# Attention and two mixture layers on one core: rows of c and gates written by one DMA, and a slot product moved

**Profiler page.** The page is one execution under the profiler, slowest core; times in us unless marked ns, Lnnn a source line. Parts: engine busy times, 40 slices in busy tenths (PEclk is TensorE's granted clock), DMA queues, the critical chain, the costliest instruction groups (busy, mean ns, idle before and its releaser), DMA issues.

```text
span 393.0 us, 8655 instructions
## 1 busy us (share of the span) xinstructions
PE 363.2 (92%) x2888; PEld 251.7 (64%) x2888; DVE 192.6 (49%) x639; ACT 170.6 (43%) x429; POOL 216.0 (55%) x423
## 2 busy tenths in 40 slices
PE   6899999999997998779699999999999999999990
PEld 5566666666563443346477777877777777777770
DVE  2699988899843011177172362722524426254210
ACT  2566777777441100052263453624525436253310
POOL 3567766666801040200537785868667478766741
PEclk9699999999999999799699999999999999999997
DMA  8987999999799999997477798877869663332432
GB/s 164 241 227 260 243 244 297 250 310 337 290 401 351 393 399 388 398 399 270 135 293 174 200 301 239 227 204 162 239 147 206 203 146 48 41 48 31 57 46 35
DMA packets 74632, 88.85 MB, mean 226 GB/s; under 512 B 44288, under 2 KB 44784, under 8 KB 74592
## 3 DMA queue, kind: packets, MB, share of 16 engines
q1 hardware_dynamic: 67504, 79.85, 61.9%
q0 software_dynamic: 5216, 8.44, 15.4%
q10 hardware_dynamic: 1872, 0.05, 0.3%
HBM read 77.33 MB, written 10.99 MB: 225 GB/s over the span
## 4 chain that ended last, share of the span: by engine, by line
PE 56%; DVE 16%; issue 14%; DMA 10%; ACT 2%; DVEq 1%; POOL 0%; ACTq 0%; POOLq 0%
PE y_bank L1572 26%; PE y_bank L1575 12%; DMA weight_ring<-in_moe_w 6%; PE h_banks L1561 5%; DVE arena L1031 4%; DVE row_sum L1039 4%; DMA slot_rows<-arena 3%; PE bank L1509 2%; PE bank L1261 2%; PE y_bank L1478 2%; DVE row_inv L1053 2%; PE h_banks L1446 2%; PE h_banks L1261 1%; DVE arena L933 1%; DVE arena L1047 1%
## 5 line engine op out<-in xcount | busy, mean ns | idle before, releaser
L1213 DVE SCALAR_TENSOR_TENSOR hT_lo<-h_banks,hT_hi 128x512 fp32r<-128x512 f32 x56 | 38.6, 691 | 111.0 <-ACT hT_hi L866 110.8
L1572 PE MATMUL y_bank<-w_hi,hT_hi 128*128 128x512 f32 x224 | 91.7, 409 | 0.4 <-ACT hT_hi L866 0.4
L1572 PE MATMUL y_bank<-w_lo,hT_hi 128*128 128x512 f32 x224 | 88.4, 395 | 0.0
L866 ACT ACTIVATE hT_hi<-h_banks 128x512 fp32r<-128x512 f32 x56 | 33.4, 598 | 99.8 <-PE y_bank L1575 52.1
L606 POOL TENSOR_TENSOR arena<-arena,row_inv 128x512 f32<-128x512 f32 (+1 forms) x48 | 49.5, 1032 | 29.2 <-DVE row_inv L1053 27.2
L543 POOL TENSOR_TENSOR turn_mark<-turn_mark 128x1 f32<-128x1 f32 x135 | 43.1, 322 | 38.3 <-DMA out_rows<-arena,add_row 12.0
L1575 PE MATMUL y_bank<-w_hi,hT_lo 128*128 128x512 f32 x224 | 59.9, 389 | 0.0
L778 ACT ACTIVATE arena<-arena,neg_max 128x256 f32<-128x256 f32 (+1 forms) x96 | 46.3, 483 | 27.0 <-DVE neg_max L1031 26.0
L701 POOL DMA_INDIRECT out_rows<-arena,add_row x28 | 44.8, 1599 | 14.0 <-issue 13.4
L1572 PEld LDWEIGHTS y_bank<-w_hi,hT_hi 128*128 128x128 f32 x224 | 44.2, 197 | 10.9 <-issue 2.7
L1575 PEld LDWEIGHTS y_bank<-w_hi,hT_lo 128*128 128x128 f32 x224 | 42.2, 188 | 8.9
(11 more groups left out here) (195 smaller groups left out, 499.5 us busy)
## 6 DMA issues: line engine op xcount, KB each, us to landing
weight_ring<-in_moe_w SPq DMA_DIRECT2D x16, 2048.0 KB, 11.8
weight_ring<-in_moe_w SPq DMA_DIRECT2D x22, 1024.0 KB, 5.5
arena<-in_moe_w SPq DMA_DIRECT2D x5, 2048.0 KB, 12.1
arena<-in_q SPq DMA_DIRECT2D x16, 192.0 KB, 6.0
arena<-in_k SPq DMA_DIRECT2D x16, 192.0 KB, 6.0
arena<-in_v SPq DMA_DIRECT2D x8, 384.0 KB, 3.9
out_rows<-zero_row SPq DMA_DIRECT2D x2, 1536.0 KB, 10.5
out_rows<-arena,add_row POOLq DMA_INDIRECT x28, 4.9
```

The source lines that it names most:

```text
L1213: vec.scalar_tensor_tensor(hidden_of(hT_lo, half), h_banks[half][:, :, 0:FR], 0.0, hidden_of(hT_hi, half), ALU.max, ALU.subtract).then_inc ...
L1572: mm(y_of(i), hT_hi[:, n, :], w[e % 2][:, n, :], start=(n == 0 and w is w_hi), stop=False)
```

**Starting point.**

- median of 3 runs: 396.31 us (394.03 to 397.52)
- the profiled execution: 395.51 us, span 393.0 us
- busy: PE 363.2, PEld 251.7, DVE 192.6, ACT 170.6, POOL 216.0 us
- 165 to 175 us: PE busy 8.46 of 10.00, granted clock 0.83, DMA 397 GB/s
- 175 to 186 us: PE busy 9.55 of 11.00, granted clock 1.00, DMA 309 GB/s
- 186 to 193 us: PE busy 3.84 of 7.00, granted clock 0.73, DMA 109 GB/s
- 193 to 230 us: PE busy 37.00 of 37.00, granted clock 0.96, DMA 216 GB/s
- 230 to 390 us: PE busy 152.88 of 160.00, granted clock 0.99, DMA 141 GB/s

**Task.**

```
# soft layer
logits = x @ phi                      # [1536, 32 slots]
d = softmax of logits over tokens;  slot_input = d.T @ x
slot_out[e] = relu(slot_input[e] @ w1[e]) @ w2[e]
c = softmax of logits over slots;   x2 = c @ slot_out
# routed layer, x2 as its input
noisy = x2 @ w_gate + log1p(exp(x2 @ w_noise)) * noise
top2, weights = the two largest experts of each token, softmax of their two values
out[token] = sum over its 2 experts of weight * (relu(x2 @ w1[e]) @ w2[e])
```

**Change tried.** Tokens are laid out so that partition p of group g holds the three neighbouring tokens 3p, 3p+1, 3p+2 instead of p, p+128, p+256. A row of three tokens (3 x 40 values, 480 bytes) is then contiguous in DRAM. c is copied by GpSimd into a tile that has the gates beside it, the gates are added up straight into the same tile, and GpSimd writes both with one DMA; the three DMAs of c (GpSimd) and the three of gates (ScalarE) are gone. The noise is loaded by one DMA instead of three. The second expert's slot products move from after the routing products to between the low parts, and two more dummy products stand before the first transpose of c.

```diff
-        noise_sb = sb("noise_sb", [P, TT, E])
+        noise_sb = sb("noise_sb", [P, NG, TPG, E])
...
         c_tok = view(TT, SLOTS)
+        slot_sb = view(NG, TPG, ROW)
+        gate_w = slot_sb.rearrange("p g t w -> p t g w")[:, :, :, SLOTS:]
...
+        def by_group(a):
+            return a.rearrange("p (t g) x -> p t g x", t=TPG)
...
-                    for t in range(TPG):
-                        sp.dma_start(noise_sb[:, t * NG:(t + 1) * NG, :],
-                                     noise.rearrange("(g t p) e -> t p g e", t=TPG, p=P)[t]).then_inc(small_loaded, 16)
+                    sp.dma_start(noise_sb.rearrange("p g t e -> p g (t e)"),
+                                 noise.rearrange("(g p t) e -> p g (t e)", t=TPG, p=P)).then_inc(small_loaded, 16)
...
-            iota(token_1[:], [[0, 2], [P, TPG], [P * TPG, NG]], 1, 1)
+            iota(token_1[:], [[0, 2], [1, TPG], [TG, NG]], 1, TPG)
...
             pool.wait_ge(c_stored, 1)
-            pool.wait_ge(soft_down_done, E)
-            for t in range(TPG):
-                pool.dma_start(slot_rows.rearrange("(g t p) w -> t p g w", t=TPG, p=P)[t, :, :, 0:SLOTS],
-                               c_tok[:, t * NG:(t + 1) * NG]).then_inc(rows_written, 16)
+            g.tensor_copy(slot_sb.rearrange("p g t w -> p t g w")[:, :, :, 0:SLOTS], by_group(c_tok)).then_inc(rows_made, 1)
 
             pool.wait_ge(weights_known, 1)
             pool.wait_ge(picked_ready, 1)
             g.tensor_tensor(gate_tmp, pick, pair_weight.unsqueeze(3).to_broadcast([P, 2, TT, E]), ALU.mult).then_inc(pairs_weighted, 1)
             pool.wait_ge(pairs_weighted, 1)
-            g.tensor_tensor(gate_w, gate_tmp[:, 0], gate_tmp[:, 1], ALU.add).then_inc(gate_w_ready, 1)
+            g.tensor_tensor(gate_w, by_group(gate_tmp[:, 0]), by_group(gate_tmp[:, 1]), ALU.add).then_inc(gate_w_ready, 1)
+            pool.wait_ge(gate_w_ready, 1)
+            pool.wait_ge(rows_made, 1)
+            pool.dma_start(slot_rows.rearrange("(g p t) w -> p g (t w)", t=TPG, p=P),
+                           slot_sb.rearrange("p g t w -> p g (t w)")).then_inc(rows_written, 16)
...
-            pool.wait_ge(rows_written, 16 * TPG)
-            pool.wait_ge(gates_written, 16 * TPG)
+            pool.wait_ge(rows_written, 16)
             pool.wait_ge(fetch_ready, 1)
...
-            act.wait_ge(gate_w_ready, 1)
-            for t in range(TPG):
-                act.dma_start(slot_rows.rearrange("(g t p) w -> t p g w", t=TPG, p=P)[t, :, :, SLOTS:],
-                              gate_w[:, t * NG:(t + 1) * NG]).then_inc(gates_written, 16)
...
-            then(vec.tensor_tensor(noisy, noisy, noise_sb[:], ALU.mult))
+            then(vec.tensor_tensor(by_group(noisy), by_group(noisy), noise_sb.rearrange("p g t e -> p t g e"), ALU.mult))
...
-                last = transpose(bank[5][:, t * P:(t + 1) * P], lT[:, t * P:(t + 1) * P])
+                last = transpose(bank[5][:, t * P:(t + 1) * P], lT.rearrange("s (p t) -> s t p", t=TPG)[:, t, :])
...
             for c in range(REST):
+                if c == 2:
+                    slots_up(1)
                 split_rest(c)
...
-            slots_up(1)
             slots_up(2)
             pe.wait_ge(w_rest_stored, REST)
-            keep_warm(6)
+            keep_warm(8)
             transpose_c4(0, used=False)
```

More of the change, by code:

```diff
@@ L241, in attention_two_moe_layers @@
         gate_tmp = view(2, TT, E)
-        gate_w = view(TT, E)
         pos_f = view(2, TT)
@@ L324, in attention_two_moe_layers @@
         weights_known, pairs_weighted, gate_w_ready, fetch_ready, first_gates_placed = sems("weights_known pairs_weighted gate_w_ready fetch_ready first_gates_placed")
-        tiles_ready, ids_made, hot_ready, slots_routed, tables_ready, rows_written, gates_written = sems(
-            "tiles_ready ids_made hot_ready slots_routed tables_ready rows_written gates_written")
+        tiles_ready, ids_made, hot_ready, slots_routed, tables_ready, rows_written, rows_made = sems(
+            "tiles_ready ids_made hot_ready slots_routed tables_ready rows_written rows_made")
         g_ready, g_stored = sems("g_ready g_stored")
@@ L1128, in split_low @@
                                   ALU.subtract).then_inc(w_lo_stored, 1)
-            dve.wait_ge(small_loaded, 16 * (3 + TPG))
+            dve.wait_ge(small_loaded, 16 * 4)
             dve.wait_ge(gate_log_ready, 1)
@@ L1398, in _ @@
             pe.wait_ge(out_bank_free, HALVES * B + 2)
-            pe.wait_ge(small_loaded, 16 * (3 + TPG))
+            pe.wait_ge(small_loaded, 16 * 4)
             for c in range(DC):
```

**Estimate beforehand.** The prediction took the stage between soft and routed layer to be bound by a wait for the last gate write; 3.0 us from an earlier gather plus 1.7 from the clock, 4.7 off 396.3, gave 391.6 us, range 389.0 to 394.6.

**Outcome.** Faster: a run takes 0.86% less time than it did.

The changed kernel took 392.75 us (median of 13 runs, 390.21 to 396.21) against 396.02 us of the kernel before, timed beside it on the same chips. The ratio is 0.9914, with a 95% interval of 0.9892 to 0.9937: 3.3 us, or 0.86%, faster. The profiled execution has a span of 389.8 us, where before it was 393.0.

The account below looks back on a forecast made before the run.

Parts of the forecast that it names:

- The landing of the write: Between soft and routed layer: GpSimd's single write, issued by 175.24 us, lands near 180.8, ahead of the table of tokens.
- a third of the pieces: Between soft and routed layer: three writes of gates and three of c become one with a third of the pieces.
- The table as the new limit: Before the first gather: it waits for the table; routing products slip 1.0 us to about 182.6; gather saves 3.0 us.
- The clock term: First eight products of the expert loop: closing the hole before them brings back about 1.7 of 1.9 us.
- "within 1%" side: Whole kernel: time within 1% of before, chance 0.40; faster by over 1% had 0.57, slower by over 1% 0.03.
- The rest of the way: From expert loop to end: TensorE runs without a stall, so both savings, 3.0 + 1.7 us, should arrive.

**Why the prediction was right, and where it was not.**

**The outcome and its main cause.** The change made the kernel 3.3 us faster (392.75 against 396.02 us, ratio 0.9914, interval 0.9892 to 0.9937). The cause is that the rows of gates reach DRAM before they are needed. Before, the last of ScalarE's three gate writes landed 10.3 us after its issue, at 185.58 us, and the first gather had to wait for it although the table of tokens was stored at 181.6. After, GpSimd's write landed 5.9 us after its issue, at 180.6, and the gather started on the table, at 183.62 instead of 186.51 us. With only the write and its layout changed, and the slot product where it was, the kernel took 393.08 us beside 395.76; with only the slot product moved, 395.95 beside 395.76. Whether the move adds something to the early write is not settled: in the trace without it TensorE's first down product came 1.2 us later, and the clock, which happened to stay up, won that back.

**The landing of the write: right in size.** The prediction put it near 180.8 us, from GpSimd's earlier writes, which took 5.6 us between equally dense weight loads (387 GB/s from 163 to 168 us, 397 GB/s from 174.7 to 180.6 us). It landed at 180.6. In two other kernels the same write took 6.1 us and 7.6 us, the latter landing after the table, so the 5.9 us are not a fixed time. A write of the same kind already in the trace, on the same queue and in the same traffic, was the right measure.

**The reason given for it: not the one that counts.** The prediction spoke of "a third of the pieces". But with the old layout, the old three writes of 1536 pieces, and GpSimd in place of ScalarE as their issuer, each landed 5.6 us after issue (393.24 us beside 395.76), and with the slot product moved as well that kernel took 390.45 us beside 395.51. The layout was not needed for the gain. What counts is the number of packets: 1584 on ScalarE's queue, in step with the weight packets (188 against 189 in one microsecond), 96 on GpSimd's queue for the same pieces. From the first packet to the landing the 1584 took 7.7 us and the 96 took 3.0; the 3.7 and 4.2 us from the first issue to the first packet are nearly the same on both queues. The pieces do matter on ScalarE's queue: the single write of 512 pieces issued by ScalarE made 528 packets, which took 4.9 us from the first to the landing, and landed 8.6 us after its issue, and that was also early enough (391.74 us beside 395.76). Either half of the edit would have done.

**The table as the new limit, 1.0 us later: right.** The prediction had the table at about 182.6 us and the first gather near 183.5, 3.0 us earlier than before. Measured: 182.46 to 182.66, and 183.62, 2.89 us earlier. The table came 1.04 us later, as forecast, but 0.20 us of it is that this execution reached the stage later; the moved slot product delayed it by 0.84 us.

**The clock term of 1.7 us: this step failed.** The prediction took it that the clock would stay up once the hole before the expert loop was closed. The first eight down products went from 3.73 to 3.46 us only, and the steps between ScalarE's copy of c and the first of them from 3.32 to 2.96 us: 0.6 us in all. The holes did not close: TensorE waited 0.86, 0.47 and 0.81 us for c and for the hidden values, where before it had waited 2.32, 0.48 and 0.36, and the granted clock of 186 to 193 us was 0.76, where before it was 0.73. With dummy products in those holes it was 1.00 and the eight products took 2.1 us, but the first of them came 0.8 us later. With holes left open the clock stayed up in two other kernels' traces (0.32, 1.40 and 0.51 us with the slot product put back; 0.90, 0.47 and 0.51 with the old layout, GpSimd's gate writes and the slot product moved) and fell in another with holes like the first of these (0.27, 1.38 and 0.51 us in the old layout with GpSimd's gate writes alone). What decides it stays open, so a saving of this kind is a chance and not a term to be added in full. The first gather also took 0.5 us longer to reach ScalarE's copy, which no term allowed for.

**The sum.** 3.0 + 1.7 = 4.7 us was forecast, 391.6 us with a range of 389.0 to 394.6. The trace shows 2.9 - 0.5 + 0.6 = 3.0 us, the runs 3.3; the 392.75 us lie in the range, and of the 1.7 us that the trace falls short of the forecast the clock term is 1.1, the slower way from the first gather to ScalarE's copy 0.5 and the gather's start 0.1. The gain of 0.86% lies on the "within 1%" side, which was given 0.40 against 0.57 for more.

**The rest of the way: right.** That TensorE runs from the start of the expert loop to the end without a stall, so that all that is gained ahead of it arrives, held in all eight traces: it is 194.9 to 195.3 us from the first product after the second transpose of c to the end. That GpSimd's copy of c, the strided transposes and the single noise load cost nothing fits the arrival at the stage, 174.04 us against 173.84; but executions differ there by up to 3.1 us, so a small cost would not be seen.

**What to carry to other kernels.**

When a small write lands late, look at the packets of its queue and not at its bytes: three writes of 48 KB of gates in all took until 11.3 us after the first issue, 7.7 us of it because they went as 1584 packets in turn with the weight loads' packets. Try the other issuing engine first, which is a change of one line; the layout is the second step. And when one wait is cut, read off what ends the next one (here the table, 4 us earlier): that gap, less what the change adds to it, is the gain, whatever the write itself saves.

**What was not expected.**

- GpSimd's queue joined small pieces into packets: 1536 pieces of 32 bytes went as 96 packets, while ScalarE's queue made one packet of each (1584). Beside the weight loads that is 5.6 against 10.3 us from issue to landing. On both queues the first packet moved only 3.6 to 4.3 us after the first issue.
- GpSimd's write of 240 KB (512 pieces of 480 bytes) took 5.9 us and its writes of 16 KB (512 pieces of 32 bytes) 5.6; in two other kernels the 240 KB took 6.1 and 7.6 us. With 15 times the bytes the write took 0.3 to 2.0 us longer.
- TensorE's clock fell or stayed up with nearly equal waits ahead of the loop: it fell after waits of 0.86, 0.47 and 0.81 us and stayed up after 0.90, 0.47 and 0.51, and the difference for the first eight products is 1.4 us (3.46 against 2.08). In another pair it fell after 0.27, 1.38 and 0.51 us and stayed up after 0.32, 1.40 and 0.51.
- With both slot products after the routing products and an early gather, ScalarE's copy of the first gathered rows came 4.2 and 4.5 us after the gather's start instead of 3.1 to 3.3, with no releaser in the profile. In both it started 1.20 us after the end of a load of 16 KB of instructions, which in the other kernels with an early gather was over at least 1.3 us before the gather landed. That the copy waited for it is likely and not shown.
